# Attention: a tile's four value products move behind the second half of the turned exponentials

**Profile.** One profiled execution on the slowest core, in us unless ns is written; L12 is line 12 of the kernel. 1 busy time (PEld: TensorE's weight loads), 2 busy tenths in 40 slices (PEclk: granted clock), 3 DMA queues, 4 the chain that ended last, 5 costly groups with the idle time before them and its releaser, 6 DMA issues.

```text
span 738.5 us, 12159 instructions
## 1 busy us (share of the span) xinstructions
PE 705.9 (96%) x4225; PEld 647.6 (88%) x4225; DVE 460.8 (62%) x869; ACT 416.5 (56%) x804; POOL 170.1 (23%) x379
## 2 busy tenths in 40 slices
PE   5999999999899998999999999999999999899997
PEld 4899999999788897999999999999999998688885
DVE  2999988999788888553243334223233235399995
ACT  2988888889777787553233324223223233377782
POOL 6545545445644421003000000000000001112201
PEclk9999999999999999999999999999999997899999
DMA  4132120217020001451121126111112123499992
GB/s 150 33 97 71 38 87 23 87 51 229 23 87 23 22 23 50 149 171 56 32 86 44 43 86 228 58 58 58 58 58 86 55 103 132 139 299 380 350 378 77
DMA packets 43873, 78.97 MB, mean 107 GB/s; under 512 B 3993, under 2 KB 22433, under 8 KB 43808
## 3 DMA queue, kind: packets, MB, share of 16 engines
q1 hardware_dynamic: 41680, 74.26, 30.1%
q0 software_dynamic: 1280, 3.65, 1.4%
q10 hardware_dynamic: 848, 0.22, 0.1%
HBM read 63.99 MB, written 8.39 MB: 98 GB/s over the span
## 4 chain that ended last, share of the span: by engine, by line
PE 61%; DVE 1%; issue 1%; ACT 1%; DMA 1%; POOL 0%; POOLq 0%; ACTq 0%; DVEq 0%
PE psum L577 27%; PE psum L597 14%; PE psum L713 6%; PE psum L753 6%; PE psum L615 2%; PE psum L503 1%; PE psum L489 1%; PE psum L730 1%; PE psum L607 1%; DMA x_g<-y_rows,gather_row 1%; PE psum L690 1%; PE psum L519 0%; PE psum L479 0%; PE psum L480 0%; DVE w_split L1041 0%
## 5 line engine op out<-in xcount | busy, mean ns | idle before, releaser
L577 PE MATMUL psum<-xt_hi,w_split 128*128 128x384 f32 x768 | 204.8, 337 | 0.6 <-DVE tokens L1027 0.6
L577 PEld LDWEIGHTS psum<-xt_hi,w_split 128*128 128x128 f32 x768 | 139.5, 188 | 2.3 <-DVE tokens L1027 0.9
L1041 DVE TENSOR_TENSOR w_split<-weight_raw,w_split 128x1024 fp32r<-128x1024 f32 x100 | 118.8, 1220 | 23.2 <-ACT w_split L829 23.0
L577 PE MATMUL psum<-xt_lo,w_split 128*128 128x384 f32 x384 | 128.5, 335 | 0.0
L1111 DVE TENSOR_TENSOR act_raw<-silu,psum 128x384 f32<-128x384 f32 x48 | 26.6, 554 | 146.1 <-PE psum L577 146.1
L829 ACT CAST w_split<-weight_raw 128x1024 fp32r<-128x1024 f32 x100 | 102.3, 1052 | 10.9 <-DMA weight_raw<-in_moe_w_dram 9.7
L797 ACT CAST et_hi<-psum 128x384 fp32r<-128x384 f32 x192 | 88.8, 488 | 34.2 <-PE psum L489 33.5
L1008 DVE CUSTOM_DVE_ANT_0 masked<-psum,penalty 128x768 f32<-128x768 f32 x96 | 91.3, 951 | 22.5 <-issue 12.1
L1017 DVE TENSOR_TENSOR et_lo<-psum,et_hi 128x384 fp32r<-128x384 f32 x192 | 97.0, 545 | 1.1 <-ACT et_hi L797 0.9
L804 ACT ACTIVATE exps<-masked,row_bias 128x768 f32<-128x768 f32 x96 | 91.2, 950 | 9.1 <-DVE row_bias L1008 8.7
L489 PE MATMUL psum<-ident,exps 128*128 128x128 f32 x576 | 92.0, 273 | 2.7 <-ACT exps L804 1.9
(11 more groups left out here) (148 smaller groups left out, 1148.6 us busy)
## 6 DMA issues: line engine op xcount, KB each, us to landing
weight_raw<-in_moe_w_dram SPq DMA_DIRECT2D x64, 512.0 KB, 5.7
q_lh<-q_hl SPq DMA_DIRECT2D x32, 192.0 KB, 2.9
weight_raw<-in_moe_w_gate_dram SPq DMA_DIRECT2D x12, 512.0 KB, 3.5
weight_raw<-in_moe_w_val_dram SPq DMA_DIRECT2D x12, 512.0 KB, 3.6
weight_raw<-in_moe_w_out_dram SPq DMA_DIRECT2D x12, 512.0 KB, 3.7
v_raw<-in_v_dram SPq DMA_DIRECT2D x8, 384.0 KB, 4.9
y_rows<-tokens SPq DMA_DIRECT2D x12, 256.0 KB, 2.8
out_dram<-tokens SPq DMA_DIRECT2D x12, 256.0 KB, 2.9
```

The costliest lines, as they stand in the source:

```text
L577: m = pe.matmul(psum[:, bank, 0:HALF], wt[:, i % SLOTS, w], x[b][:, kk, cols], start=(n == 0), stop=(n == 3 * KD - 1))
L1041: dve.tensor_tensor(w_lo[:, i % SLOTS], weight_raw[:, i % STAGES], w_hi[:, i % SLOTS].bitcast(f32), ALU.subtract).then_inc(s_lo)
```

**Old kernel.**

- median of 3 runs: 737.85 us (736.71 to 738.75)
- the profiled execution: 740.31 us, span 738.5 us
- TensorE busy, share of the span: 705.9 us, 96%
- VectorE busy: 460.8 us, 62%
- ScalarE busy: 416.5 us, 56%
- GpSimd busy: 170.1 us, 23%

**Reference program.**

```python
mask = q_bucket[:, :, :, None] == k_bucket[:, :, None, :]
scores = scale * np.matmul(q, k.transpose(0, 1, 3, 2))
scores = np.where(mask, scores, -1000000000.0)
scores = scores - np.max(scores, axis=-1, keepdims=True)
attn = np.exp(scores)
attn = attn / (np.sum(attn, axis=-1, keepdims=True) + 1e-09)
return np.matmul(attn, v).astype(np.float32)
```

**Modification.** On TensorE, in each iteration, the call that makes four value products moves from between the two score halves to the end of the iteration, behind the second half of the turned exponentials. Nothing else differs: not the products, not the buffers, not the other engines' programs.

```diff
@@ pe_program, the loop over u
                 scores(u + 1, 0)
             if prepare and BEFORE[j] is not None:
                 prep_head(h + 1, BEFORE[j])
-            if 0 <= g < GROUPS:
-                values(g, part)
             if j == 5 and token_step(h, j) is not None:
                 transpose_tokens(0, token_step(h, j), prep_space(("tokens", token_step(h, j))))
             if u + 1 < UNITS:
...
                 turn_group(g - 1)
             if 0 <= u - 1 < UNITS:
                 transpose_exps(u - 1, 1)
+            if 0 <= g < GROUPS:
+                values(g, part)
```

**Outcome.** New time over old: 1.030, so slower.

The kernel takes 760.46 us (median, 758.65 to 760.87) where the kernel before, run beside it, takes 738.15 us: a ratio of 1.030, with a 95% interval of 1.0278 to 1.0323. It is slower by about 22 us. The profiled execution took 760.87 us, its span is 759.1 us.

A forecast was written before the change was run, and what follows sets the result against it. The prediction took TensorE, busy 97% of the shown stretch, to set the attention stage's pace. Added waits of 15 x 1.7 + 15 x 0.1 = 27 us, less a little earlier idle time, gave 764 us, 750 to 778 us in 8 cases of 10.

The forecast's parts named there:

- The chain's members: From a group's last product to TensorE's next turn: product's tail, ScalarE's copy and high part, VectorE's low part, hand-overs; 1.9 us.
- The large wait: Tiles j = 5, where TensorE has only two score halves (about 0.7 us) under the chain: it stands about 1.2 us.
- The small wait: Tiles j = 2, where six key-bit products join the score halves (about 1.8 us): TensorE stands 0.1 us.
- The follow-up wait: After the j = 5 wait, VectorE needs about 3.3 us to the next-but-one turn, TensorE's work 2.76 us: 0.5 us more.
- An offset: Idle time that TensorE had before the change, to be taken off the 27 us of new waits as "a little".
- The sum per head: Waits added over 30 groups, half at j = 5 and half at j = 2: 15 x 1.7 + 15 x 0.1 = 27 us.
- The way to the other side: Attention stage: ScalarE's and VectorE's lead hides the chain, adjoining score halves cut idle TensorE; about 733 us; faster by over 0.3%: 0.04.

**Why the prediction was right.**

**The cause.** TensorE turns (transposes) each tile's exponentials; ScalarE takes the high part of what was turned and VectorE the low part; twelve value products then make the output of a group of three tiles, and ScalarE copies it out of its bank. The kernel became 22.3 us slower (738.15 to 760.46 us, ratio 1.030, 1.0278 to 1.0323) because a group's last value product ends one stretch of TensorE's work later, and TensorE's next turn depends on it over three engines. ScalarE's copy of the group's output waits for that product; the high part of the next turned tile stands behind the copy in ScalarE's order and waits for the same product to free its buffer; VectorE's low part waits for the high part; and the next turn waits for the low part to leave its bank. This chain takes 1.96 us from the last product's start to the turn's. Before, TensorE had a score half, two turns and the next tile's start to do meanwhile. After, little more than two score halves is left: it starts nothing for 1.09 us in one tile of each head and for 0.41 us in another. This is shown from both ends. With the last four products alone put back, the other eight still at the end, the kernel took 741.7 us and a head 16.80 us, where the change has 18.18 us and the kernel before 16.69 us. With all twelve left at the end, and the chain cut in the first nine heads by a third pair of buffers for the high and low parts and a later copy, those heads took 16.95 us and the kernel 750.71 us. The last 0.1 us a head of the first run, and the 0.26 us of the second, were not run down.

**The chain's members were right, its length nearly.** The prediction named the copy, the high part, the low part and the turn, and added up 1.9 us from a product's tail of 0.17 us, 0.49, 0.49 and 0.55 us and four hand-overs of 0.06 us. Such a sum begins where TensorE can start its next pass, and from there the trace has 1.79 us in both kinds of tile (the 1.96 us above count the product's own 0.17 us too). Two terms were off. The high part starts 0.37 us behind the copy's start, not 0.55 us, since it starts before the 0.48 us of the copy have ended; and the turn starts 0.70 us behind the low part's start, not 0.61 us. That the high part's two waits stand one behind the other was argued and then shown: with a third pair of buffers alone the kernel took 760.17 us, nothing gained, and with the copy alone moved behind the high parts the chain shrank by only 0.32 us and the kernel took 757.39 us. The Trainium skill, "Perfetto Trace Analysis", section "Tensor Engine Instruction (MATMUL, LD_WEIGHTS)", says that ScalarE and VectorE are strictly first in, first out; the run with the third pair of buffers agrees, as its free high part started 0.37 us behind the copy that waited 1.45 us.

**The large wait was right.** About 1.2 us were predicted for the tiles before which TensorE has only two score halves; 1.09 us were measured; the chain was shorter by about as much.

**The small wait was mis-sized.** For the tiles with six key-bit products in between the prediction left 0.1 us open, taking TensorE's work there for 1.8 us, about 1.1 us of it the six products. They occupy TensorE for 0.59 us, the whole stretch for 1.38 us, and 0.41 us stay open. How the 1.1 us came about the prediction doesn't say; the trace's row for the six lasts 0.73 us, and the next pass starts before its end.

**The follow-up wait was too large.** VectorE, late with the low part, was to hold the turn after the next for another 0.5 us. It was 0.25 us, and the row that ends it is the exponentials', which waited for VectorE's mask: the delay came through, halved.

**An offset was larger than allowed for.** The gap in front of the key buckets' products, 0.62 us a head before, fell to 0.30 us. These products come 2.05 us behind VectorE's reduction of the key bits in both kernels; TensorE, having stood still earlier in the head, now comes to them later and waits less. Part of the new idle time so only takes the place of old idle time. The prediction had taken off about 1 us for this in the whole kernel; 0.3 us a head are about 5 us.

**How near the number came is in part luck.** The sum per head was 1.8 us forecast and 1.49 us measured, which is why the time came out at 760.5 and not 764 us. By the gaps, the small wait was 0.3 us larger than forecast, while the large wait was 0.1 us smaller, the follow-up 0.25 us smaller and the old idle time took off 0.3 us: the first error hides half of the other three.

**The way to the other side did not come.** The prediction's rival was that the other engines' lead hides the chain and that adjoining score halves save idle time. The 16 waits for the low part between 30 and 180 us show no such lead. And with the last four products put back, but no value products between the score halves in four of six tiles, the kernel was 0.4% slower than before (1.0021 to 1.0056), not faster.

**What to carry to other kernels.**

In a loop that runs over several engines, ask of an instruction that moves who waits for its last result, and how much work the waiting engine's path leaves under that chain; four products that by their data could stand in either place cost 3% because a buffer, a copy and the next turn hung on the last of them. Add the chain up from the durations of its members and hand-overs, and set against it what TensorE still has to start before it meets the chain's end. Size that work by the distance from start to start, not by the duration of a pipelined pass; and when a wait has two conditions in one engine's order, lifting one alone may bring little or nothing (760.17 us and 757.39 us here, against 760.46 us).

**What the runs showed of the hardware that was not expected.**

VectorE's penalty (the instruction that makes a tile's bucket mask) lasts 0.41 us at the median of its 96 in the kernel before. But once a head it starts 0.27 us behind a GpSimd instruction of 1.01 us that splits the next head's keys, and then it lasts 0.96 us, until 0.22 us behind GpSimd's end (from 101.84 us on, for instance). With all products at the end, the copy behind the high parts and a third pair of buffers, it also meets the split of the values, which waits for a group's last product as well, and lasts 1.06 us:

```profile
99.19 1.01 POOL L1255 TENSOR_TENSOR v_split<-v_raw,v_split 128x384 fp32r<-128x384 f32 x1
99.36 1.06 DVE L1014 TENSOR_SCALAR penalty<-key_bucket,bucket 128x768 bf16<-128x768 bf16 x1 [0.42 <-ACT key_bucket L804]
```

The penalty ends at 100.42 us, 0.22 us behind GpSimd's end at 100.20 us. That the one holds the other up was not tested by itself. The Trainium skill, "SBUF — State Buffer", section "Summary: rules for kernel authors", says that the second of a VectorE and a GpSimd instruction to issue is blocked until the first has finished, if VectorE is in a mode that uses two ports, or has two inputs in SBUF while GpSimd reads there; the row agrees in kind, though not to the end, since a penalty of 0.41 us that began only at 100.20 would have ended at 100.61 us.
